# Reordering three engines' queues at the start of a tail of split matrix products

### What does this kernel compute?

```python
# q, k, v: (2, 8, 576, 64)
scores = (q @ k.transpose(0, 1, 3, 2)) / 8
kth = np.partition(scores, -32, axis=-1)[..., -32:-31]
attn = softmax(np.where(scores >= kth, scores, -1e9))
x = heads_side_by_side(attn @ v)                 # (1152, 512)
h = x @ w_in                                     # (1152, 2048)
y = (np.maximum(h, 0) + alpha * np.minimum(h, 0)) @ w_out
out = ((y @ w_a) * (y @ w_b)) @ w_o              # 1152x512 @ 512x1536 twice, then 1536x512
```

### What does the change do?

- VectorE computes the first unit's two differences itself, at the head of its mix; GpSimd did so before. The counts of `differed` move by one unit.
- ScalarE copies the third unit's products, and makes the second unit's high part, ahead of the high parts of y's sums 2 and 1 in the second token block. VectorE mixes the third unit ahead of their low parts.
- GpSimd makes the fourth chunk's five sums in two pieces, two ahead of the fifth unit's differences and three behind them. Its high and low parts are made one unit later.
- VectorE makes the slope of the last piece of the feed-forward block ahead of the low part of the first chunk's pure weights.

```diff
-Q_SUM_AT = {4: 3, 5: 4, 6: 5} | {2 * f - 4: f for f in range(6, FC2)}
-Q_HI_AT = {4: 3, 6: 4, 7: 5} | {2 * f - 3: f for f in range(6, FC2)}
-Q_LO_AT = {4: 3, 6: 4, 7: 5} | {2 * f - 3: f for f in range(6, FC2)}
+Q_SUM_AT = {5: 4, 6: 5} | {2 * f - 4: f for f in range(6, FC2)}
+Q_HI_AT = {5: 3, 6: 4, 7: 5} | {2 * f - 3: f for f in range(6, FC2)}
+Q_LO_AT = {5: 3, 6: 4, 7: 5} | {2 * f - 3: f for f in range(6, FC2)}
...
-            def sums_of_q(f):
+            def first_sums_of_q(f):
                 pool.wait_ge(raw_in[f % RAWS], 16 * (f // RAWS + 1))
...
-                for m in (1, 3, 4, 6, 7):
+                for m in (1, 3):
+                    one, two, sign = w_terms(f, m)
+                    nc.gpsimd.tensor_tensor(q_sum[f % QS][:, Q_SLOT[m], :, :], one, two, sign)
+
+            def last_sums_of_q(f):
+                for m in (4, 6, 7):
                     one, two, sign = w_terms(f, m)
                     last = nc.gpsimd.tensor_tensor(q_sum[f % QS][:, Q_SLOT[m], :, :], one, two, sign)
                 last.then_inc(q_summed, 1)
...
             sums_of_q(2)
-            differences(0)
             late_sum_of_y(6)
             late_sum_of_y(7)
             for u in range(1, len(UNITS)):
+                if u == 4:
+                    first_sums_of_q(3)
                 differences(u)
+                if u == 4:
+                    last_sums_of_q(3)
                 lo_of_g2(u - 1)
                 if u in Q_SUM_AT:
                     sums_of_q(Q_SUM_AT[u])
...
             hi_of_wo(1)
+            keep_products(2)
+            hi_of_g2(1)
             hi_of_y(1, 2)
             hi_of_y(1, 1)
-            keep_products(2)
-            hi_of_g2(1)
             hi_of_y(1, 6)
...
+                if u == 0:
+                    c12 = m_sb[:, 0, 1, 0:n]
+                    dve.wait_ge(kept_out, 2)
+                    nc.vector.tensor_tensor(c22, c22, c12, ALU.subtract).then_inc(differed_first, 1)
+                    dve.wait_ge(kept_out, 3)
+                    dve.wait_ge(differed_first, 1)
+                    nc.vector.tensor_tensor(c11, c11, c22, ALU.add).then_inc(differed_first, 1)
+                    dve.wait_ge(differed_first, 2)
+                else:
+                    dve.wait_ge(differed, 2 * u)
                 dve.wait_ge(product_done, 7 * u + 5)
-                dve.wait_ge(differed, 2 * u + 2)
                 nc.vector.tensor_tensor(c11, z_out, c11, ALU.add).then_inc(mixed, 1)
...
             lo_of_g(LAST_UP + 3)
+            slope_and_sum(LAST_SEQ)
             lo_of_q_pure(0)
-            slope_and_sum(LAST_SEQ)
             lo_of_q_sums(0)
...
             lo_of_y(1, 4)
+            mix(2)
             lo_of_y(1, 2)
             lo_of_y(1, 1)
-            mix(2)
             lo_of_y(1, 6)
```

More of the change, by code:

```diff
@@ L239, in attention_ffn @@
         kept_out = sem("kept_out")
+        differed_first = sem("differed_first")
         differed = sem("differed")
@@ L614, in sums_of_q @@
                 last.then_inc(q_summed, 1)
+            def sums_of_q(f):
+                first_sums_of_q(f)
+                last_sums_of_q(f)
             def differences(u):
@@ L621, in differences @@
                 pool.wait_ge(kept_out, 3 * u + 3)
-                pool.wait_ge(differed, 2 * u + 1)
+                pool.wait_ge(differed, 2 * u - 1)
                 nc.gpsimd.tensor_tensor(s1, s1, s3, ALU.add).then_inc(differed, 1)
@@ L921, in keep_products @@
                         act.wait_ge(mixed, 6 * (u - 2) + 6)
-                        act.wait_ge(differed, 2 * (u - 2) + 2)
+                        if u >= 3:
+                            act.wait_ge(differed, 2 * (u - 3) + 2)
                     nc.scalar.activation(m_sb[:, u % 2, place, 0:n], ps[:, banks(u)[name], 0:n],
```

### What did one profiled run look like?

One profiled execution on the slowest core, in us unless ns is written; L12 is line 12 of the kernel. 1 busy time (PEld: TensorE's weight loads), 2 busy tenths in 40 slices (PEclk: granted clock), 3 DMA queues, 4 the chain that ended last, 5 costly groups with the idle time before them and its releaser, 6 DMA issues.

```text
span 632.6 us, 11674 instructions
## 1 busy us (share of the span) xinstructions
PE 597.0 (94%) x4332; PEld 496.5 (78%) x4332; DVE 509.3 (81%) x1000; ACT 367.5 (58%) x670; POOL 310.1 (49%) x337
## 2 busy tenths in 40 slices
PE   8786799999999999999999999979899999999997
PEld 6564576676788887887777788779798999999996
DVE  6999999999999999999999327884476665666544
ACT  4799786686887877877676624463423333333220
POOL 0035244428578554455545521763686554556340
PEclk8798789999999999999999999998899999999999
DMA  8999492242133422134241051230011030201004
GB/s 283 373 373 382 159 308 67 88 129 89 45 97 97 130 77 82 60 117 128 75 125 42 34 150 39 75 125 1 33 34 68 1 102 0 67 1 34 2 0 150
DMA packets 32679, 67.07 MB, mean 106 GB/s; under 512 B 2800, under 2 KB 10992, under 8 KB 32496
## 3 DMA queue, kind: packets, MB, share of 16 engines
q1 hardware_dynamic: 32480, 66.27, 31.6%
q10 hardware_dynamic: 144, 0.07, 0.0%
HBM read 52.69 MB, written 13.63 MB: 105 GB/s over the span
## 4 chain that ended last, share of the span: by engine, by line
DVE 53%; PE 39%; POOL 4%; issue 3%; ACT 1%; DMA 1%; ACTq 0%; DVEq 0%; POOLq 0%
DVE top L1001 26%; DVE work L1009 24%; PE ps L1483 6%; PE ps L1485 6%; PE ps L1484 6%; PE ps L1502 4%; PE ps L1503 4%; PE ps L1504 4%; POOL q_sum L613 2%; PE ps L1311 1%; PE ps L1309 1%; PE ps L1310 1%; PE ps L1350 1%; PE ps L1352 1%; PE ps L1351 1%
## 5 line engine op out<-in xcount | busy, mean ns | idle before, releaser
L1001 DVE MAX8 top<-work 128x8 f32<-128x576 f32 x210 | 148.3, 749 | 0.0
L1483 PE MATMUL ps<-y_hi,q_hi 128*128 128x256 f32 (+1 forms) x336 | 101.6, 302 | 6.8 <-ACT m_sb L923 5.4
L1009 DVE MATCH_REPLACE8 work<-top,work 128x576 f32<-128x576 f32 x140 | 103.0, 745 | 0.0
L1485 PE MATMUL ps<-y_hi,q_lo 128*128 128x256 f32 (+1 forms) x336 | 101.2, 301 | 0.0
L1484 PE MATMUL ps<-y_lo,q_hi 128*128 128x256 f32 (+1 forms) x336 | 101.1, 301 | 0.0
L923 ACT ACTIVATE m_sb<-ps 128x256 f32<-128x256 f32 (+1 forms) x72 | 28.9, 411 | 115.4 <-PE ps L1485 115.4
L1483 PEld LDWEIGHTS ps<-y_hi,q_hi 128*128 128x128 f32 x336 | 65.4, 195 | 8.5 <-ACT m_sb L923 5.9
L1484 PEld LDWEIGHTS ps<-y_lo,q_hi 128*128 128x128 f32 x336 | 65.4, 195 | 0.8
L689 ACT ACTIVATE p_sb<-s_sb,ends 128x576 f32<-128x576 f32 x72 | 56.5, 787 | 16.1 <-POOL span L520 16.1
L620 POOL TENSOR_TENSOR m_sb<-m_sb 128x256 f32<-128x256 f32 (+1 forms) x24 | 22.2, 925 | 88.2 <-ACT m_sb L923 88.2
L1485 PEld LDWEIGHTS ps<-y_hi,q_lo 128*128 128x128 f32 x336 | 65.4, 195 | 0.0
(11 more groups left out here) (126 smaller groups left out, 1621.4 us busy)
## 6 DMA issues: line engine op xcount, KB each, us to landing
v_sb<-in_v SPq DMA_DIRECT2D x36, 320.0 KB, 2.9
s_dram<-keep_sb SPq DMA_DIRECT2D x16, 576.0 KB, 5.9
s_sb<-s_dram SPq DMA_DIRECT2D x16, 576.0 KB, 4.2
k_sb<-in_kT SPq DMA_DIRECT2D x23, 288.0 KB, 3.2
w_ends<-in_w_ab SPq DMA_DIRECT2D x12, 512.0 KB, 3.6
win_raw<-in_w_in SPq DMA_DIRECT2D x4, 1024.0 KB, 8.1
wout_raw<-in_w_out SPq DMA_DIRECT2D x4, 1024.0 KB, 10.3
wo_sum<-in_w_o SPq DMA_DIRECT2D x12, 256.0 KB, 2.9
```

The lines of the kernel that those rows point to most:

```text
L1001: largest = nc.vector.max(top32[:, pair.par, c, 8 * r:8 * r + 8], work[:, c, :] if r else s_sb[:, pair.slot, c, :])
L1009: nc.vector.match_replace(work[:, c, :], top32[:, pair.par, c, 8 * r:8 * r + 8], work[:, c, :] if r else s_sb[:, pair.slot, c, :], -3.0e38)\
L1483: nc.tensor.matmul(place, w_hi, t_hi, start=opens and k == 0, stop=False, skip_group_check=True)
L1485: done = nc.tensor.matmul(place, w_lo, t_hi, start=False, stop=k == 1, skip_group_check=True)
```

### How long did it take before?

| what | us |
|---|---|
| median of 3 runs | 634.3 |
| the profiled execution's own time | 634.36 |
| its span | 632.6 |
| TensorE (PE) busy | 597.0 (94%) |
| VectorE (DVE) busy | 509.3 (81%) |
| ScalarE (ACT) busy | 367.5 (58%) |
| GpSimd (POOL) busy | 310.1 (49%) |
| TensorE busy, 426 to 440 us, granted clock | 14.00 of 14.00, 0.82 |
| TensorE busy, 450 to 456 us, granted clock | 2.85 of 6.00, 0.91 |
| TensorE busy, 500 to 540 us, granted clock | 40.00 of 40.00, 1.00 |

### What happened to the run time?

Run time went down by 0.89%.

The changed kernel takes 629.08 us, median of 6 executions (627.73 to 629.95), against 634.39 us (634.05 to 635.43) before: 5.3 us less, ratio 0.9911 with a 95% interval of 0.9899 to 0.9922. The forecast was 625.3 us with a range of 622.5 to 628.5.

What follows compares the result with a forecast made beforehand. The prediction took TensorE to bound the tail from 456 us on, so time won earlier reaches the end. Its terms, 4.9 - 0.7 + 5.1 - 1.3 + 1.0 = 9.0 us won, gave 625.3 us, range 622.5 to 628.5.

Steps and rivals of the forecast that it cites:

- the wait ahead of the first output products: First output products would wait for POOL's (GpSimd's) low part of the second unit, giving back 0.7 us.
- VectorE's first differences: First unit: VectorE's differences start some 0.6 us before POOL's ended, POOL is free earlier; 1.0 us won.
- First stop and its half clock: TensorE's stop of about 2.2 us for the third unit's copies, plus 2.7 us at half clock: 4.9 us won.
- The half clock that the forecast counted only for the old stops: Slower TensorE after the two old stops: 2.7 us behind the first, an estimated 1.9 us behind the second.
- Second stop: TensorE's 3.2 us wait while ScalarE idled for the fourth chunk's sums, plus 1.9 us half clock: 5.1 us won.
- 1.3 us given back: Seventh unit waits 1 to 1.5 us for VectorE's low parts of the fourth chunk; 1.3 us in the sum.
- The slope moved ahead: Slope ahead of the first chunk's low part: gains little, since that low part ends later by as much.
- The fear that VectorE would be late for the fourth unit: Fourth and seventh units each wait 3 us, plus 2.7 us half clock per stop: 11.4 us lost; slower, chance 0.02.

### Why was the prediction wrong in size and right in kind?

**The main cause held.** The forecast was that TensorE bounds this part, that it stops twice for a copy because ScalarE's in-order queue stands behind something else, and that the new orders remove both stops. The kernel became 5.3 us shorter (629.08 against 634.39 us) because TensorE no longer stops twice for ScalarE's copies out of PSUM, 2.27 and 3.15 us, nor works at half clock behind these stops. ScalarE had run into sums that weren't ready, of y in the one case and of weights in the other, with copies that TensorE needed waiting behind them. With the third unit's order alone the kernel took 631.72 us, 2.6 us less than the kernel before beside it; with the fourth chunk's part alone 630.89 us, 3.4 us less. The trace after shows neither stop, and a clock of 1.00 from 414 to 470 us. Everything behind the seventh unit's first copy is unchanged, 167.9 us before and 167.8 after, so what is won ahead of it reaches the end, as forecast.

**The forecast of 625.3 us, a gain of 9.0, was 3.7 us too much.** Two of its terms failed by about 1 us each, the wait ahead of the first output products and the gain from VectorE's first differences, and 1.3 us more lie between the traced execution and the median. Its steps:

- *First stop and its half clock, 4.9 us.* Right: 2.27 us of stop, and four products that took 5.5 us where they take 2.8 at full clock.
- *"Of that I give back 0.7 us, because the first output products then wait for POOL's low part."* This is the step that failed most. They waited 1.80 us, 1.1 more, and it was VectorE's two low parts of w_o that ended last, which the forecast doesn't name. Before the change these took 1.29 us, while GpSimd was idle; the change moves GpSimd's differences and low part beside them, and they took 2.91 us. With these two moved ahead, where they took 1.28 us, TensorE waited 1.09 us, and now for GpSimd's low part: so the named wait exists, at 1.1 us instead of 0.7, and VectorE's adds the other 0.7 us. Of that, moving them gave only 0.25 us by the seventh unit, since VectorE's sums of y then took 3.17 us instead of 2.10.
- *The half clock that the forecast counted only for the old stops.* A stop like the new one of 1.8 us can bring it too. In the changed kernel's two traces, executions of 627.73 and 628.41 us, it did not; the other eight of its ten executions took 628.88 us or more. A kernel that differs only later on was traced at 629.25 us: there the output products behind a stop of 1.81 us ran at half clock, and 1.6 us were lost. With the stop cut to 1.09 us all four executions took 627.5 to 627.6 us. So I infer that most of the 1.3 us between the changed kernel's first trace and its median is this. It is not shown: no execution of the changed kernel itself was traced with it, and two things could take a share. The time up to the last tile of y differed by 0.62 us between its two traces. Of the seven sets of executions taken after the forecast, the traced one was the fastest in four. The mean clock of a whole execution (0.980 to 0.986 in the untraced ones) can't settle it, because half clock comes and goes in the first 100 us: it was 0.984 in both traces without the late half clock and 0.980 in the one with it, but also 0.981 in the execution of 627.62 us, which had none there.
- *VectorE's first differences, 1.0 us.* Not found. The forecast let VectorE begin them sooner than GpSimd had ended them; but the two took 0.96 and 1.62 us beside GpSimd's sums, and the first mix began 0.76 us later than before, not sooner. TensorE's two stops for the ends of mixes, 0.59 and 0.84 us, became one of 1.25 us, 0.2 us less. With the differences put back on GpSimd the kernel took 628.39 against 628.94 us, while its trace was 0.6 us longer in that stretch: the sign is open.
- *Second stop, 5.1 us, with 1.3 us given back.* From the first output product to the seventh unit's first copy it was 33.94 us before and 30.69 after, 3.25 us won against 3.8 forecast. The stop was 3.15 us, and the new waits were 0.16 us for an addition and 0.94 us for the low parts of the fourth chunk, 1.1 us where 1.3 was forecast; but the half clock cost 1.2 us (3.25 + 1.1 - 3.15) and not the estimated 1.9. Splitting the fourth chunk's sums did nothing that can be told: in one piece, with the later high and low parts kept, the kernel took 629.17 us.
- *The slope moved ahead "gains little".* It gained 0.4 us: from ScalarE's copy of the last but one piece of g to that of the last tile it was 409.67 - 399.02 = 10.65 us before and 409.76 - 399.52 = 10.24 after. All five traces with the slope moved have 10.23 or 10.24 us there, all three without it 10.65. The forecast had the low part of the first chunk end later by as much; moved behind the slope it took 0.68 us, where it had taken 1.23.
- *The start.* VectorE's first ranking began at 5.43 us in the trace before and at 6.04 us in the one after. Nothing that the change moves runs that early, and it differs from execution to execution (5.30 to 6.23 us in the traces). But the two traces of kernels without the later high and low parts of the fourth chunk have 5.30 and 5.43, the six with it 5.79 to 6.23: whether that is chance stays open.

The steps add up in the traces: 0.4 + 3.5 (17.6 us against 21.1 from the copy of the last tile to the first output product) + 3.25 = 7.1 us, less 0.6 us of later start, is 6.5 us, against 6.6 us between the two profiled executions. The 1.3 us to the median I put down to the clock behind the 1.8 us stop; that is inferred and not shown.

The fear that VectorE would be late for the fourth unit did not come true: its first three copies are 0.88 us apart, as before. The time given for that case, 636.5 us, is a slip too: 634.3 - 9.0 + 11.4 is 636.7.

### What carries over to other kernels?

When one in-order engine feeds another, look for what stands at the head of its queue: a copy that frees the busiest engine should not be behind work whose input isn't ready. Price the instructions that you move, and those that they come to run beside, by what will run together afterwards and not by their rows of before: here two that stayed where they were in the queue went from 1.29 to 2.91 us. And count a stop of TensorE with the slower clock behind it. Here one of five traces had it even behind a stop under 2 us; a single trace may show none of it, so hold it against the median.

### What did the runs show of the hardware that I had not expected?

VectorE and GpSimd slowed each other where VectorE read both operands from SBUF: two low parts of w_o took 2.91 us beside GpSimd and 1.29 without, and the second of VectorE's first differences (128x256) 1.62 us beside it. GpSimd's own difference of that size took 0.74 us before the change, while VectorE waited, and 1.13 us beside VectorE after it. A VectorE instruction of the same size (128x256) with one operand in PSUM took 0.42 us whether GpSimd worked or not. The Trainium skill has this rule (SBUF — State Buffer, § Who interferes with whom): a VectorE instruction with two SBUF inputs contends with a GpSimd instruction that reads SBUF, while one with at most one such input, outside the modes that use both ports, does not. The traces agree, with 2.91 against 1.29 us in the one case and 0.42 us either way in the other.

A stop of 1.80 or 1.81 us at the same place was followed by full clock in two traces and by half clock, about 1.4 us after work had resumed and for 3.4 us, in a third. Stops of 2.26 to 3.15 us came with half clock in every trace that has one, but for different lengths: the four products after the stop of 2.27 us took 5.5 us in one execution, and after one of 2.26 us 4.4 us in another (429.94 - 425.52). The Trainium skill (TensorE: Matmul & The Clock Gate, § Part 1) says of the rise to the higher clock that its moment varies from run to run, since the monitor runs freely and doesn't start anew with the kernel. These traces show a difference from run to run for the fall as well, and for a stop under 2 us.
